# Later low weights on GpSimd and a reordered passage between a dense layer and eight experts

## What was changed

Four things move. Half a first product of the first expert tile is put ahead of the dense layer's last second product. The ranks come behind the other half, and the counts come behind the first half product of the second tile; they are written to the bank `misc` and not to `acc[1]`, and the wait for their being read is now ahead of the next use of `misc`. GpSimd waits for the table before the first two low pieces of the second expert, and for the third tile's x before the other two.

```diff
@@ -553,9 +553,6 @@
             pe.wait_ge(consts_in, 16 * 4)
             for c in range(NCHUNK):
                 round_(c)
-            for f in range(NF - LAG, NF):
-                gemm2(last, f)
-
             def first_half(t, parity, half, banks, hi, lo):
                 for x, w in ((hi, w_hi), (hi, w_lo), (lo, w_hi)):
                     if half == 0 and x is lo:
@@ -566,6 +563,14 @@
                                        start=(k == 0 and x is hi and w is w_hi),
                                        stop=(k == KD - 1 and x is lo))
                 return mm
+
+            for f in range(NF - LAG, NF):
+                if f == NF - 1:
+                    pe.wait_ge(g_done, NCHUNK * NF - 1)
+                    pe.wait_ge(w1_lo, KD)
+                    pe.wait_ge(xe_hi_done, 1)
+                    first_half(0, 0, 0, h_banks, *xe[0])
+                gemm2(last, f)
 
             def first_product(t, parity):
                 pe.wait_ge(xe_hi_done, t + 1)
@@ -605,21 +610,18 @@
             turn_rows(last, 2, spare_banks[2])
             gate_logits(last, acc[0], [1, 2])
             pe.wait_ge(g_done, NCHUNK * NF)
-            pe.wait_ge(w1_lo, KD)
-            pe.wait_ge(xe_hi_done, 1)
-            first_half(0, 0, 0, h_banks, *xe[0])
+            first_half(0, 0, 1, h_banks, *xe[0]).then_inc(e1_done, 1)
             ranks(last, acc[2])
-            first_half(0, 0, 1, h_banks, *xe[0]).then_inc(e1_done, 1)
-            pe.wait_ge(rstep, R_SMALL * NCHUNK)
-            pe.matmul(acc[1][:, 0:NE], tri_sb[:, 1, :], before[:, 0, :], start=True, stop=True).then_inc(counts_full, 1)
             pe.wait_ge(xe_hi_done, 2)
             first_half(1, 0, 0, s_banks, *xe[1])
+            pe.wait_ge(rstep, R_SMALL * NCHUNK)
+            pe.matmul(misc[:, 0:NE], tri_sb[:, 1, :], before[:, 0, :], start=True, stop=True).then_inc(counts_full, 1)
             pe.wait_ge(ranks_read, NCHUNK)
-            pe.wait_ge(counts_read, 1)
             transpose_hidden(0)
             first_half(1, 0, 1, s_banks, *xe[1]).then_inc(e1_done, 1)
             pe.wait_ge(logits_read, NCHUNK)
             second_product(0, 0, 0)
+            pe.wait_ge(counts_read, 1)
             transpose_x(2)
             transpose_hidden(1)
             pe.wait_ge(table_ready, 1)
@@ -1087,7 +1089,7 @@
             thr = smalls[0:1, off:off + NE * NTH].rearrange("p (e k) -> p e k", e=NE)
             pre = smalls[0:1, off + NE * NTH:off + NE * NTH + NE * NE].rearrange("p (e k) -> p e k", e=NE)
             dve.wait_ge(counts_full, 1)
-            nc.vector.tensor_copy(cnt[:, 0, :], acc[1][0:1, 0:NE]).then_inc(counts_read, 1)
+            nc.vector.tensor_copy(cnt[:, 0, :], misc[0:1, 0:NE]).then_inc(counts_read, 1)
             dve.wait_ge(counts_read, 1)
             link(nc.vector.tensor_tensor(cnt[:, 6, :], cnt[:, 0, :], cnt[:, 5, :], ALU.subtract))
             link(nc.vector.tensor_tensor(cmp18, cnt[:, 6, :].unsqueeze(2).to_broadcast([1, NE, NTH]), thr, ALU.is_gt))
@@ -1220,9 +1222,11 @@
 
             pool.wait_ge(x_in, 16 * AHEAD_TILES)
             dispatch(last)
-            split_w1(1)
+            pool.wait_ge(table_ready, 1)
+            split_w1(1, range(KD // 2))
+            pool.wait_ge(xe_ready, AHEAD_TILES + 2)
+            split_w1(1, range(KD // 2, KD))
             write_tile(0)
-            pool.wait_ge(table_ready, 1)
             with pool.Fori(0, NE - 2) as e:
                 expert_tiles(e, True)
             with pool.Fori(NE - 2, NE) as e:
```

## What the kernel has to compute

```python
x = attention(q, k, v)                      # 2304 tokens x 512
h = x @ w_in                                # 512 -> 2048
g = h * tanh(softplus(h))
x = g @ w_out                               # 2048 -> 512
logits = x @ w_gate
e_idx = argmax(logits, axis=1)              # one of 8 experts
gate_w = softmax(logits)[arange(N), e_idx]
eom = sigmoid(x @ w_output_gate)
for e in range(8):
    mask = e_idx == e
    h = maximum(x[mask] @ w1[e], 0.0)       # 512 -> 1024
    out[mask] = gate_w[mask, None] * eom[mask, e, None] * (h @ w2[e])   # 1024 -> 512
```

## Where the time went without the edit

| | |
|---|---|
| median of 3 runs | 820.58 us (818.92 to 822.98) |
| profiled execution, its own time | 820.29 us |
| its span in the profile | 818.4 us |
| TensorE matmul busy | 783.1 us, 96% |
| VectorE busy | 523.2 us, 64% |
| ScalarE busy | 393.7 us, 48% |
| GpSimd busy | 263.7 us, 32% |
| TensorE on the chain that ended last | 92% of the span |

### Its profile

How to read it: one execution, slowest core, us unless ns; L and a number is a source line. 1 busy time by engine, 2 the same in 40 slices (tenths; PEclk the granted TensorE clock), 3 DMA queues, 4 the chain that set the end, 5 groups by cost and what they waited for, 6 DMA issues and landing times.

```text
span 818.4 us, 13142 instructions
## 1 busy us (share of the span) xinstructions
PE 783.1 (96%) x4432; PEld 661.0 (81%) x4433; DVE 523.2 (64%) x1090; ACT 393.7 (48%) x946; POOL 263.7 (32%) x197
## 2 busy tenths in 40 slices
PE   5799999999999999999999999978999999999995
PEld 4688888888888888888888989756888888888883
DVE  5766665567656755676557345585786777777752
ACT  5588766655666666556655656622312113113000
POOL 5366411113111321122112336650325055155100
PEclk9999999999999999999999999998999999999998
DMA  9941111112111111112100303146573546644110
GB/s 332 352 126 36 36 36 36 36 36 76 37 36 36 60 51 36 36 33 78 32 5 1 142 1 103 65 142 244 171 221 121 169 146 199 193 142 140 52 39 26
DMA packets 33778, 79.06 MB, mean 97 GB/s; under 512 B 3936, under 2 KB 4736, under 8 KB 33728
## 3 DMA queue, kind: packets, MB, share of 16 engines
q1 hardware_dynamic: 17152, 34.22, 13.6%
q10 hardware_dynamic: 13456, 33.92, 12.5%
q0 software_dynamic: 3120, 10.26, 3.2%
HBM read 65.75 MB, written 12.64 MB: 96 GB/s over the span
## 4 chain that ended last, share of the span: by engine, by line
PE 92%; DVE 4%; ACT 1%; DMA 1%; issue 1%; SPq 0%; POOL 0%; DVEq 0%; POOLq 0%
PE acc L441 25%; PE ps_h L426 24%; PE ps_h L565 14%; PE acc L589 14%; PE ps_s L391 4%; PE misc L410 2%; PE acc L578 2%; PE ps_s L403 2%; DVE u_sb L1095 1%; PE misc L538 1%; DMA x_row<-dispatched_x 1%; PE misc L452 1%; PE acc L410 1%; PE acc L403 1%; PE misc L468 0%
## 5 line engine op out<-in xcount | busy, mean ns | idle before, releaser
L1155 POOL TENSOR_TENSOR g_lo<-u_sb,g_hi 128x384 fp32r<-128x384 f32 x96 | 97.2, 1013 | 327.3 <-DVE g_hi L875 327.2
L426 PE MATMUL ps_h<-xT_hi,w_hi 128*128 128x384 f32 x384 | 134.1, 349 | 1.2 <-DVE xT_lo L858 1.2
L426 PE MATMUL ps_h<-xT_hi,w_lo 128*128 128x384 f32 x384 | 130.3, 339 | 0.0
L426 PE MATMUL ps_h<-xT_lo,w_hi 128*128 128x384 f32 x384 | 130.3, 339 | 0.0
L713 ACT ACTIVATE u_sb<-u_sb 128x384 f32<-128x384 f32 x96 | 50.3, 524 | 161.5 <-DVE u_sb L864 161.5
L441 PE MATMUL acc<-w_hi,g_hi 128*128 128x512 f32 x288 | 121.0, 420 | 1.1 <-POOL g_lo L1155 1.1
L441 PE MATMUL acc<-w_hi,g_lo 128*128 128x512 f32 x288 | 113.5, 394 | 0.0
L864 DVE TENSOR_SCALAR u_sb<-ps_h 128x384 f32<-128x384 f32 x96 | 53.5, 558 | 93.9 <-PE ps_h L426 92.2
L441 PE MATMUL acc<-w_lo,g_hi 128*128 128x512 f32 x288 | 113.5, 394 | 0.0
L658 ACT ACTIVATE w_hi<-stage 128x1024 f32 (+1 forms) x32 | 31.9, 1049 | 113.2 <-issue 106.7
L1163 POOL TENSOR_TENSOR w_lo<-stage,w_hi 128x1024 f32 (+1 forms) x32 | 75.7, 2393 | 27.3 <-ACT w_hi L658 19.8
(11 more groups left out here) (163 smaller groups left out, 1464.9 us busy)
## 6 DMA issues: line engine op xcount, KB each, us to landing
stage<-in_w ACTq DMA_DIRECT2D x36, 512.0 KB, 5.2
stage<-in_pack SPq DMA_DIRECT2D x43, 352.0 KB, 3.0
stage_w<-in_w ACTq DMA_DIRECT2D x28, 512.0 KB, 4.2
x_row<-dispatched_x SPq DMA_DIRECT2D x22, 258.0 KB, 2.7
w_loaded<-in_w_in SPq DMA_DIRECT2D x8, 512.0 KB, 8.0
w_loaded<-in_w_out SPq DMA_DIRECT2D x8, 512.0 KB, 8.6
dispatched_x<-x2T SPq DMA_DIRECT2D x9, 258.0 KB, 5.7
w_loaded<-in_pack SPq DMA_DIRECT2D x4, 352.0 KB, 8.1
```

The lines of the kernel that those rows point to most:

```text
L426: mm = pe.matmul(ps_h[f % 2][:, 0:CHUNK], w[:, o:o + P], x[:, c % 2, k, :], start=(k == 0 and w is w_hi and x is xT_hi), stop=(k == KD - 1 ...
L1155: nc.gpsimd.tensor_tensor(g_lo[:, n % RING, :], u_sb[:, n % RING, :], g_hi[:, n % RING, :].bitcast(F32), ALU.subtract).then_inc(g_lo_done, 1)
```

## Expected

TensorE, busy 96% of the span, was taken to bound the kernel, leaving its idle time and slow matmuls to win. The terms 7.5 + 2.0 + 1.1 - 0.5 gave 10.1 us: 810.5 us predicted, range 807 to 815.

## Timing with the edit

Run time went down by 0.77%.

The changed kernel takes 814.76 us (median of 6 runs, 814.33 to 816.78) beside 820.44 us (818.92 to 822.98) for the kernel before in the same runs: ratio 0.9923, 95% interval 0.9904 to 0.9943, 5.7 us faster. The forecast gain was 10 us. The median lies inside the forecast range by 0.24 us, and two of the six executions (816.70 and 816.78) lie above it.

A forecast was written before the change was run, and what follows sets the result against it.

The forecast's parts named there:

- the wait of 7.48 us for the hidden halves: Second product's wait behind VectorE's 9.60 us table operation; starting GpSimd behind the table should close it, winning 7.5 us.
- the third tile's x: Load ahead of the third tile, issued near 547 instead of 555.90; gives back 0 to 3 us, summed as neutral.
- The slow matmuls: Second product's first ten matmuls behind the old hole, 4.40 us in all; about 2 us to be won.
- The reordering: End of the dense layer: the half product put forward fills TensorE's 1.14 us wait for GpSimd, counted as 1.1 us.
- The blocked copies: VectorE's small copies beside GpSimd's other two pieces; second tile's hidden halves up to 4.7 us later, charged 0.5 us.

## Afterwards

### Why half of the forecast gain came

**The main cause of the measured outcome.** The gain comes from GpSimd's low weight pieces no longer running beside VectorE's table. Before, one table operation over 64 numbers took 9.60 us, as long as GpSimd's four pieces lasted; after, it takes 0.21. With GpSimd's wait for the table alone, and TensorE's list as before, the kernel took 814.38 us, as with the whole change (814.76); with the reordered list alone it took 820.28 us beside 820.59, and in its traced execution an operation over 8 numbers took 9.88 us. The forecast had this mechanism right: the wait of 7.48 us for the hidden halves went to nothing.

**The step that failed: the third tile's x.** The forecast took the load of that x to follow from the table and to be issued near 547 us, once the table came 9 us earlier. It allowed TensorE's wait to grow by 0 to 3 us over the 1.39 us of before, and then charged nothing for it in the sum. The load was issued at 551.17, the second product ended at 549.99 where 551 was forecast, and TensorE waited 7.46 us, 6.1 us more than before. Two things make up the wait:

- The issue, which was mis-sized. The load stands behind two conditions, the table and the landing of the last scattered rows. Before, the table came last, near 552.4, and hid the other. After, the scatter landed at 547.70, 5.63 us after its issue at 542.07, and SyncE began its 3.47 us of register loads only then. With those register loads ahead of the wait for the rows the load was issued at 548.44, the wait was 4.57 us and the kernel took 811.95 us: 2.8 us of the missing gain.
- The transfer, which was sized rightly: it took 6.14 us beside the weight loads that ScalarE issues when the table is ready, within the 4 to 7 us that were allowed for it, but its upper part was not charged. With those loads held back it took 2.51 us, and the kernel took 811.38 us, 3.4 us less than the change as made.

**The slow matmuls did not go.** About 2 us were counted for matmuls at half clock behind the old hole. The new hole is as long, and the granted clock behind it is 0.50 from 555 to 560 us. By the chain of waits the first product of the third tile took 6.75 us where it had been 5.84, the turning of the hidden rows 1.71 where it had been 0.87, and that of x 1.08 where it had been 0.66: 2.2 us, the whole term given back. Such a term belongs to a hole, not to a place; it may be counted only if no other hole opens.

The sum in measured terms is then 7.5 us for the old wait, 1.1 for the filled one, 0.8 for a pause ahead of the third tile's product that vanished into the new wait, less 6.1: 3.3 us. The two profiled executions show 3.3 to 4.1 us from tile to tile through the experts, 0.5 of it gained before 524 us, where nothing was changed. In their last second product the kernel before had nine matmuls at half clock or on the way to it, the kernel after none: 7.33 and 5.74 us, another 1.6 us, which the change does not explain. The medians differ by 5.7; how much of that is such clock luck at places that the change does not touch was not isolated. By the measured terms alone the time would have been near 817 us, above the range; that it fell inside owes something to what the account leaves unexplained. The clock does vary between executions: over 18 more executions the kernel before had a mean granted clock of 0.986 to 0.993, and the one of them that took 814.31 us had 0.993, while the six of the kernel after had 0.989 to 0.991. Whether the long table operation was there in that one execution no trace shows.

**The reordering.** The forecast gave 1.1 us for filling TensorE's wait for GpSimd at the end of the dense layer. That wait did go, but it lies ahead of the wait for x, and the half product put there also makes the last rows, and so their scatter and that x, later: the first scatter was issued at 539.51 in the changed kernel and at 538.60 before, although the changed kernel's execution was 0.5 us ahead when it came to the passage. The time with GpSimd's wait alone, without the reordering and without the split of the four pieces, was the same within the measurement.

**The blocked copies.** The forecast said that VectorE's hidden halves could come up to 4.7 us later, hidden mostly by the first product ahead of them. Two copies of 128x2 took 1.84 and 2.31 us beside GpSimd's last two pieces, 0.17 us each otherwise, 3.8 us together. TensorE started the second product behind them at 567.18 us with no wait; the half microsecond charged was not needed.

**What sort of operation is caught.** Two sorts: those with two inputs in SBUF, as the table's, and the copies from SBUF to SBUF. VectorE's split of the hidden rows, which reads a bank of PSUM, took 0.69 us inside GpSimd's pieces of 543.22 to 547.99 us, as everywhere else. Not everything that reads SBUF alone is caught. In the kernel before, at other places:

```profile
485.45 2.40 POOL L1163 TENSOR_TENSOR w_lo<-stage,w_hi 128x1024 fp32r<-128x1024 f32 x1
486.50 0.18 DVE L901 TENSOR_REDUCE r<-logits 128x3 f32<-128x24 f32 x1
486.72 1.18 DVE L902 TENSOR_TENSOR rt<-logits,r 128x24 f32<-128x24 f32 x1
487.93 0.18 DVE L903 TENSOR_TENSOR rt<-rt,smalls 128x24 f32<-128x24 f32 x1
...
586.49 9.48 POOL L1163 TENSOR_TENSOR w_lo<-stage,w_hi 128x1024 f32 x4 [6.68 <-ACT w_hi L658]
590.34 0.93 DVE L1067 COPY meta<-meta 128x2 f32<-128x2 f32 x1
591.30 2.34 DVE L1069 COPY meta<-meta 128x2 f32<-128x2 f32 x1
```

Beside GpSimd's single piece the reduction, with one input, took its usual 0.18 us. The two-input operation behind it took 1.18 us and ended at 487.90, with the piece (487.85); the next one, on its own, took 0.18. The Trainium skill, GPSIMD Engine Reference, Key points, says that GpSimd shares its SBUF interfaces with VectorE, with contention where the VectorE instruction has two SBUF inputs or runs in a two-port mode. The trace agrees for two SBUF inputs (9.60, 9.88 us) and shows the copies held too (1.84, 2.31 us); which mode these ran in no run here shows.

### What to carry to other kernels

A tiny VectorE operation with two SBUF inputs can cost as much as the GpSimd tensor operations beside it; give a serial table chain that everything waits for a stretch in which GpSimd has no elementwise work. Before counting the gain of closing a hole, list every condition of the next thing the bounding engine needs, not only the one that came last in the trace, and put each at its own time; the hidden one becomes the hole. And take the slow clock behind a hole as part of the price of whatever hole is left.

### What the runs showed of the hardware that was not expected

- An operation over 8 or 64 numbers was held through all four of GpSimd's pieces (9.88 and 9.60 us), while each of the two copies was let go with the end of one piece (560.20 plus half of 4.71 is 562.56; the first copy ended at 562.58). In the kernel before, too, two copies beside a run of four pieces were let go one piece apart, at 591.27 and 593.64 us, while that run lasted to 595.97. Why one waits for four and the other for one stays open.
- The held addition started at 546.07 us, 0.60 us ahead of GpSimd's first piece as the trace shows it, and the same addition took 0.16 us in the changed kernel. So a start just ahead of GpSimd's is no protection, at least by these spans, which are rough on GpSimd.
- A load of 258 KB took 2.51 us alone and 6.14 to 7.09 us beside weight loads issued by another engine, at 408 GB/s in all in the changed kernel. The Trainium skill, DMA: Bandwidth & Descriptors, section "Issuing engines are not separate DMA queues", says that loads started from different engines run on the same 16 DMA engines and interleave; the traces agree.
- TensorE's clock behind a wait: at half after 7.46 us of idle and after 4.57 us, at full after 2.76 us in the kernel with GpSimd's wait alone. And it fell between 532.2 and 534.1 us in three of the six traced executions, with no wait of TensorE over 0.42 us in the five microseconds ahead, and stayed at full there in the other three. What set it off no run shows.
